# Writing the causal mask into the decay rows on GpSimd instead of adding it in PSUM on TensorE

### Which function is being tuned?

```python
# batch 2, heads 8, seq 576, head_dim 64
scores = scale * q @ k.T
cum = cumsum(log(clip(f, 1e-4, 1)), axis=-1)
decay = cum[:, :, :, None] - cum[:, :, None, :]
scores = where(causal_upper, -1e9, scores + decay)
attn = softmax(scores)
out = attn @ v
# then: x = heads side by side; out = moe2(moe(x))
```

### What was edited?

For pair 0 nothing changes but the names of the tiles. From pair 1 on, each of the four wide query tiles has a decay region of its own, W = 128, 256, 384, 512 columns for both heads, loaded by one DMA each. When all six DMAs of a pair have landed, GpSimd overwrites the diagonal 128x128 blocks of each region (both heads in one instruction) with 1e30 above the diagonal, four instructions a pair, and VectorE waits for a count of them (`c_masked`). TensorE's two mask products of these tiles go. The last tile of a pair keeps its mask product and its decay row, in a buffer of its own (`cbj`). A pair's decay loads are now 128, 256, 384 and 512 columns for two heads on 128 partitions, and the two loads of 576 columns on 64 partitions.

```diff
+OFF = [sum(W[0:t]) for t in range(LAST)]
...
-        cb = sb("cb", [P, 2, 3, S], F32, att)
+        cbt = sb("cbt", [P, 2, 2, sum(W[0:LAST])], F32, att)
+        cbj = sb("cbj", [P, 2, S], F32, att)
...
             def load_decay(p):
                 if p >= 2:
                     sp.wait_ge(maxed, UNITS * (p - 1))
-                sp.dma_start(cb[:, p % 2, 0:2, :], c_dram[2 * p:2 * p + 2, :].partition_broadcast(P)).then_inc(c_in[p % 2], 16)
+                for t in range(LAST):
+                    sp.dma_start(cbt[:, p % 2, :, OFF[t]:OFF[t] + W[t]],
+                                 c_dram[2 * p:2 * p + 2, 0:W[t]].partition_broadcast(P)).then_inc(c_in[p % 2], 16)
                 for hh in range(2):
-                    sp.dma_start(cb[64 * hh:64 * hh + 64, p % 2, 2, :],
+                    sp.dma_start(cbj[64 * hh:64 * hh + 64, p % 2, :],
                                  c_dram[2 * p + hh:2 * p + hh + 1, :].partition_broadcast(64)).then_inc(c_in[p % 2], 16)
...
+            for p in range(1, PAIRS):
+                pool.wait_ge(c_in[p % 2], 96 * ((p + 1) // 2))
+                for t in range(LAST):
+                    diagonal = cbt[:, p % 2, :, OFF[t] + Q0[t]:OFF[t] + W[t]]
+                    g.affine_select(out=diagonal, in_=diagonal, compare_op=ALU.is_ge, fill=MASK, base=0,
+                                    pattern=[[0, 2], [-1, P]], channel_multiplier=1).then_inc(c_masked, 1)
...
                     for hd in range(2):
                         r = slice(64 * hd, 64 * hd + 64)
-                        mm(bank(hd, W[t]), q_t[r, p % 2, qs], k_t[r, p % 2, 0:W[t]], start=True, stop=False)
-                    for hd in range(2):
+                        last = mm(bank(hd, W[t]), q_t[r, p % 2, qs], k_t[r, p % 2, 0:W[t]], start=True, stop=(p >= 1))
+                    for hd in range(2 if p == 0 else 0):
                         last = mm(bank(hd, P, Q0[t]), ident_b[:], mask_b[:], start=False, stop=True)
...
-                elif t == 0 and hd == 0:
-                    dve.wait_ge(c_in[p % 2], 48 * ((p + 1) // 2))
+                elif p >= 1 and t < LAST and hd == 0:
+                    dve.wait_ge(c_masked, LAST * (p - 1) + t + 1)
+                elif p >= 1 and t == LAST:
+                    dve.wait_ge(c_in[p % 2], 96 * ((p + 1) // 2))
                 if n >= 3:
                     dve.wait_ge(pt_ps, units_to(n - 3))
+                at = OFF[t] if p >= 1 and t < LAST else 0
                 if t < LAST:
-                    to, src, c = sc[:, n % 3, hd, 0:W[t]], bank(hd, W[t]), cb[:, p % 2, hd, 0:W[t]]
+                    to, src, c = sc[:, n % 3, hd, 0:W[t]], bank(hd, W[t]), cbt[:, p % 2, hd, at:at + W[t]]
```

More of the change, by code:

```diff
@@ L106, in program @@
         pt2 = sb("pt2", [P, 2, NT, G2], F32, att)
-        spare = sb("spare", [P, 7424], F32, att)
+        spare = sb("spare", [P, 4608], F32, att)
         q_nat = sb("q_nat", [P, 2, NT, P], F32, att)
@@ L174, in program @@
         f_steps, f_log = sem("f_steps"), sem("f_log")
+        c_masked = sem("c_masked")
         c0_ps, c0_a, c0_v, c0_joint = sem("c0_ps"), sem("c0_a"), sem("c0_v"), sem("c0_joint")
@@ L461, in _ @@
             for hh in range(2):
-                g.tensor_copy(cb[64 * hh:64 * hh + 64, 0, 2, :], cb[64 * hh:64 * hh + 64, 0, hh, :]).then_inc(c0_joint, 1)
+                g.tensor_copy(cbj[64 * hh:64 * hh + 64, 0, :], cbt[64 * hh:64 * hh + 64, 0, hh, 0:S]).then_inc(c0_joint, 1)
                 pool.wait_ge(c0_joint, hh + 1)
+            for p in range(1, PAIRS):
[4 more added lines that the diff above has]
+                                    pattern=[[0, 2], [-1, P]], channel_multiplier=1).then_inc(c_masked, 1)
             pool.wait_ge(consts, 1)
@@ L864, in first_sums @@
                 act.wait_ge(c0_ps, 1 if a == 0 else 2)
-                A.activation(cb[:, 0, 0, a:b], bank(4, b - a), ACT.Copy).then_inc(c0_a, 1)
+                A.activation(cbt[:, 0, 0, a:b], bank(4, b - a), ACT.Copy).then_inc(c0_a, 1)
             first_sums(0, 256)
@@ L1070, in first_sums @@
                 dve.wait_ge(c0_ps, 1 if a == 0 else 2)
-                V.tensor_copy(cb[:, 0, 1, a:b], bank(5, b - a)).then_inc(c0_v, 1)
+                V.tensor_copy(cbt[:, 0, 1, a:b], bank(5, b - a)).then_inc(c0_v, 1)
             first_sums(0, 256)
@@ L1087, in maximum @@
                     dve.wait_ge(c0_joint, 2)
-                elif t == 0 and hd == 0:
-                    dve.wait_ge(c_in[p % 2], 48 * ((p + 1) // 2))
+                elif p >= 1 and t < LAST and hd == 0:
+                    dve.wait_ge(c_masked, LAST * (p - 1) + t + 1)
+                elif p >= 1 and t == LAST:
+                    dve.wait_ge(c_in[p % 2], 96 * ((p + 1) // 2))
                 if n >= 3:
                     dve.wait_ge(pt_ps, units_to(n - 3))
+                at = OFF[t] if p >= 1 and t < LAST else 0
                 if t < LAST:
-                    to, src, c = sc[:, n % 3, hd, 0:W[t]], bank(hd, W[t]), cb[:, p % 2, hd, 0:W[t]]
+                    to, src, c = sc[:, n % 3, hd, 0:W[t]], bank(hd, W[t]), cbt[:, p % 2, hd, at:at + W[t]]
                 else:
-                    to, src, c = sc[:, n % 3].rearrange("p h c -> p (h c)")[:, 0:S], bank(0, S), cb[:, p % 2, 2, :]
+                    to, src, c = sc[:, n % 3].rearrange("p h c -> p (h c)")[:, 0:S], bank(0, S), cbj[:, p % 2, :]
                 V.tensor_tensor_reduce(out=to, in0=src, in1=c, scale=1.0, scalar=3.0e38, op0=ALU.add, op1=ALU.min,
```

### Where does the old version spend its time?

How to read it: one execution, slowest core, us unless ns; L and a number is a source line. 1 busy time by engine, 2 the same in 40 slices (tenths; PEclk the granted TensorE clock), 3 DMA queues, 4 the chain that set the end, 5 groups by cost and what they waited for, 6 DMA issues and landing times. The chain is left out here.

```text
span 535.9 us, 8995 instructions
## 1 busy us (share of the span) xinstructions
PE 523.9 (98%) x3366; PEld 455.5 (85%) x3366; DVE 318.0 (59%) x655; ACT 286.5 (53%) x579; POOL 35.1 (7%) x53
## 2 busy tenths in 40 slices
PE   8999999999999999999999999999999999999994
PEld 4566666667899999999999999899999999999993
DVE  4556666769656988865747474866434443354341
ACT  4677777756646786563636273666333333333340
POOL 5000000000722000000000000000002000020002
PEclk9999999999999999999999999999999999999998
DMA  5967674100688466556263622543001000010001
GB/s 116 249 164 212 194 227 136 24 1 1 218 290 305 136 214 220 199 190 236 78 236 83 234 79 79 158 124 112 0 2 59 2 0 1 0 60 1 0 2 59
DMA packets 51100, 63.01 MB, mean 118 GB/s; under 512 B 30512, under 2 KB 30544, under 8 KB 51056
## 3 DMA queue, kind: packets, MB, share of 16 engines
q1 hardware_dynamic: 48448, 57.38, 34.2%
q0 software_dynamic: 1520, 4.75, 2.4%
q10 hardware_dynamic: 1088, 0.30, 0.3%
HBM read 57.65 MB, written 4.77 MB: 116 GB/s over the span
## 5 line engine op out<-in xcount | busy, mean ns | idle before, releaser
L303 DVE TENSOR_TENSOR slot<-stage,slot 128x1024 fp32r<-128x1024 f32 x80 | 95.7, 1221 | 15.7 <-ACT slot L296 15.4
L1033 ACT ACTIVATE act_t<-ps,half 128x384 f32<-128x384 f32 x48 | 27.9, 581 | 108.9 <-PE ps L809 108.9
L296 ACT ACTIVATE slot<-stage 128x1024 fp32r<-128x1024 f32 x80 | 81.8, 1053 | 5.2 <-DMA stage<-in_moe_w_dram 3.3
L1394 DVE SCALAR_TENSOR_TENSOR act_t<-act_t 128x384 f32<-128x384 f32 x48 | 26.8, 558 | 91.1 <-ACT act_t L1033 91.1
L807 PE MATMUL ps<-y_t,slot 128*128 128x384 f32 x192 | 64.8, 338 | 0.0
L809 PE MATMUL ps<-y_t,slot 128*128 128x384 f32 x192 | 64.6, 336 | 0.0
L808 PE MATMUL ps<-y_t,slot 128*128 128x384 f32 x192 | 64.4, 336 | 0.0
L818 PE MATMUL ps<-slot,g_t 128*128 128x512 f32 x144 | 56.7, 394 | 0.7 <-DVE g_t L1387 0.7
L819 PE MATMUL ps<-slot,g_t 128*128 128x512 f32 x144 | 56.6, 393 | 0.0
L820 PE MATMUL ps<-slot,g_t 128*128 128x512 f32 x144 | 56.0, 389 | 0.0
L990 ACT ACTIVATE hid<-ps 128x288 fp32r<-128x288 f32 (+3 forms) x64 | 24.7, 386 | 54.0 <-PE ps L749 53.8
(11 more groups left out here) (193 smaller groups left out, 1077.1 us busy)
## 6 DMA issues: line engine op xcount, KB each, us to landing
stage<-in_moe_w_dram SPq DMA_DIRECT2D x32, 1024.0 KB, 5.4
cb<-c_scratch SPq DMA_DIRECT2D x7, 576.0 KB, 4.6
stage<-in_moe_w_in_dram SPq DMA_DIRECT2D x6, 512.0 KB, 3.8
stage<-in_moe_w_out_dram SPq DMA_DIRECT2D x6, 512.0 KB, 3.6
x_sorted<-x_scratch SPq DMA_DIRECT2D x9, 258.0 KB, 4.6
q_nat<-in_q_dram SPq DMA_DIRECT2D x16, 128.0 KB, 2.6
v_nat<-in_v_dram SPq DMA_DIRECT2D x16, 128.0 KB, 2.5
cb<-c_scratch SPq DMA_DIRECT2D x14, 144.0 KB, 4.9
```

The source lines that it names most:

```text
L296: nc.scalar.activation(s[:, 0, at], stages[n_buf][:, at], ACT.Copy).then_inc(w_hi, 1)
L303: nc.vector.tensor_tensor(s[:, 1, at], stages[stage_of(g)[0]][:, at], s[:, 0, at].bitcast(F32), ALU.subtract).then_inc(w_lo, 1)
```

### How long did it take before?

| | before |
|---|---|
| time, median of 3 | 537.65 us |
| profiled execution's own time | 537.88 us |
| its span | 535.9 us |
| PE busy | 523.9 us (98%) |
| VectorE / ScalarE busy | 318.0 / 286.5 us |
| GpSimd (POOL) busy | 35.1 us (7%) |
| first and last L1096 | 13.7 and 113.0 us |
| L558, 128 columns bf16, in the attention | x64, 9.1 us, mean 224 ns |
| GpSimd affine_select of 128x128, in the prologue | 0.29, 0.29 and 0.69 us |
| decay loads before the last pair | 576 KB x1 and 144 KB x2 a pair |

### What happened to the run time?

New time over old: 1.028, so slower.

The changed kernel took 552.75 us (median of 4 runs, 551.95 to 552.96) against 537.71 us for the kernel before in the same comparison. The ratio is 1.028, with a 95% interval from 1.0262 to 1.0297: slower by 15.0 us. The forecast was 534.8 us.

The account below looks back on a forecast made before the run. The prediction took TensorE to bound the attention, busy 12.98 of 13.00 us in a pair's stretch. It summed 537.65 - 3.4 + 0.6 = 534.85 us and predicted 534.8 us, range 533.0 to 538.5 us.

Parts of the forecast that it names:

- the slack of a pair's load: Attention, pair 4's decay load: some 6.6 us between landing and first use, of which the added work uses 5.4 us.
- the term for the start: Start of attention: first expert weights and decay rows of pair 1 or 2 may come late once, costing 0.6 us.
- three more issues: DMA queue, each pair: three added DMA issues at 0.50 us take 1.5 us, within the load's slack.
- The rival: Attention loads: small packets fill DMA engines, VectorE waits about 1.5 us in four to five pairs, about 540.5 us; slower 0.15.
- The gain: TensorE's queue in attention: two mask products leave each of 28 tiles, saving 0.12 us a tile, 3.4 us.
- GpSimd's step: Attention: four affine_selects a pair on idle GpSimd; the first mask takes about 0.6 us of the load's slack.
- The stages behind the attention: After the attention: they start from its result and move with it; no size of their own.
- the first load of expert weights: Start of attention, DMA engines busy 0.85 of the time: may come late once, part of the 0.6 us taken off.

### Why was the prediction wrong?

**What the loss is.** The change replaces one load of 576 KB a pair, in rows of 4608 bytes, by four loads of 1280 KB in rows of 512 to 2048 bytes, all partitions reading the same few rows of HBM. With these loads alone, TensorE's mask kept and GpSimd left out, the kernel took 558.2 us, 20.9 us above the kernel before, and VectorE waited 15.9 us for them in six pairs, as long as it waits in the changed kernel. With the loads of before, and GpSimd making the masked regions out of the loaded row, it took 535.4 us. So the cause of the measured outcome is the loads: they land after VectorE and TensorE need them. Two thirds of the loss arise at the start: the first tile of pair 3 began at 59.68 us in place of 49.94, 9.7 us of the 15.4 by which pair 7 was late.

**The step that failed: the slack of a pair's load, and the term for the start.** The prediction let a load have 6.6 us of slack and let it use 5.4: 1.5 us of issues, 704 KB at the mean of 216 GB/s, and the first mask. For pair 4 the price came out nearly right. From the first issue to the start of the mask it took 12.2 us, where the whole load had taken 7.7, and the mask took 0.5 us: 5.1 us more. The slack did not. The 5.5 us to landing was the median of six pairs' first DMA, while that of pair 4 took 6.4 us, and the use waits for the last of three DMAs, which landed at 59.0 us with the use at 63.45: 4.4 us. In addition the SyncE queue, whose issues take longer under the new loads, reached the load 0.7 us later after the pair before (2.1 us in place of 1.4). 5.8 us against 4.4 is the 1.4 us by which pair 4 followed pair 3 later than before (14.9 us in place of 13.5).

For the start, where the prediction said that it is tightest, it took off 0.6 us once. Measured were 9.7 us to pair 3. The load of pair 1 took 11.8 us from its issue to the mask, where the whole load had taken 5.3: 6.5 us more, not the 4.8 of the sum, since its bytes, the old ones too, came at a lower rate (1568 KB in 11.8 us is 136 GB/s, 864 KB in 5.3 us 167). And the queue reached the load of pair 2 at 32.39 us, before at 25.53, so VectorE used it at 44.19 in place of 36.61 us. That a late load delays the issue of the next ones stood nowhere in the sum.

**What about the loads costs it.** One property at a time nearly vanishes in the slack: 704 KB more in long rows cost 1.8 us, the old bytes in rows of 576 bytes cost nothing (537.3 us, with as many DMA packets as the changed kernel), three more issues cost nothing (537.3 us). Together they cost 20.9 us. With the same sizes and rows read from 128 distinct places it was 7.6 us (545.0 us, runs from 542.5 to 548.1), so some 13 us belong to reading one place many times in short rows (or to that tensor's place; the run doesn't separate the two). With all bytes of the change in rows of 10,240 bytes the changed kernel took 542.3 us in place of 552.75. In both, nothing more was lost from pair 3 on. The Trainium skill, "DMA: Bandwidth & Descriptors", section "Specifications", puts the smallest transfer for full rate at 512 bytes. The trace doesn't agree for these broadcasts at the start of the attention: from 14 to 18 us, rows of 512 to 2048 bytes of one place came at 144 GB/s on the mean, those of distinct places at 253 and the long rows of before at 264 (other loads included). Over longer stretches it shows no such gap: 255 GB/s from 63 to 76 us in the changed kernel.

**The rival was named, and given too little.** The strongest way to the other side was described as it happened, small packets, late rows, VectorE waiting in several pairs, but at 1.5 us in four to five pairs, 540.5 us, and with a chance of 0.15. It was 15.9 us in six pairs, the longest 5.3 us. The late issues told above made it dearer, and so did the clock. While TensorE stood for 4.9 us in pair 2 its granted clock fell from 1.00 to 0.50 (2.4 to 1.2 GHz), and it worked through the next 3 us at that rate:

```profile
38.00:43.00 5.00, 1.90 (x20) 1.30 (x14) 0.42 (x1) 1.24 (x3) 0.00 (x0) 0.86 0.95 252
43.00:45.00 2.00, 0.24 (x2) 0.24 (x4) 0.81 (x5) 0.47 (x2) 1.35 (x4) 0.50 0.89 153
45.00:48.00 3.00, 3.00 (x14) 2.22 (x14) 1.45 (x6) 0.74 (x3) 0.14 (x1) 0.50 0.73 144
48.00:50.00 2.00, 2.00 (x12) 0.93 (x12) 0.71 (x3) 2.00 (x7) 0.00 (x0) 0.89 0.95 371
```

The third number from the end of a row is the granted clock. It fell once more behind the wait of pair 6 (0.87 from 102 to 115 us). The Trainium skill, "TensorE: Matmul & The Clock Gate", section "Part 1: The HAM clock gate", describes the half rate as the state of an idle TensorE; the trace agrees, with 0.50 in the later part of the wait and behind it.

**The gain was over-sized as well.** The prediction took 0.12 us of TensorE's queue for each of 28 tiles, 3.4 us. With the products left out and nothing else changed the kernel took 536.1 us, 1.15 us less. In the first tile of a pair the transposes do start 0.12 us earlier behind the scores, but 0.04 us comes back in them, and in the 256-column tile TensorE then waits 0.24 us for VectorE's copy of the probabilities, which the mask had covered. A pair gets 0.22 us shorter, not 0.48.

**What was right.** GpSimd's step costs nothing that can be seen: without it, and without any mask, the changed kernel took 555.4 us (552.4 to 559.4), no less than the change. Three more issues cost nothing by themselves. The stages behind the attention moved with it, 20.7 us from the last pair to the routing's first mask, 20.8 before. And the first load of expert weights did come late once, by 3.2 us for ScalarE, as the prediction feared.

**What the idea is worth.** With the loads of before and the regions built by GpSimd from the loaded row (3.6 us a pair on an idle engine), the kernel took 535.4 us, 0.9965 of the kernel before (0.9952 to 0.9977).

### What carries over to other kernels?

When an edit cuts one long load into several, price the whole load anew at the rate of its new form, from a stretch of the trace where such rows move, and not only the added bytes at a mean rate; above all where many partitions read the same short row. Count slack from the landing of the last transfer that the use waits for, pair by pair and not from a median, and price the first pairs by themselves: there the queue is fullest, and what is late delays the issue of what follows. Where a copy in another layout is needed on the chip, an idle engine can make it in SBUF from data that has landed. TensorE products that leave a queue should be priced with the next wait behind them, not by their place alone.

### What did the hardware show that I had not expected?

- Reads of the same rows by all partitions were slow at the start when the rows were short: 95 to 176 GB/s at 512 to 2048 bytes from 14 to 18 us, where distinct rows (of another tensor) moved at 201 to 342 GB/s. Rows of 576 bytes of the same place began alike, at 119 GB/s.
- During these loads the DMA engines' share was 0.30 to 0.46 and the queue was nevertheless held up: two joint loads took 2.35 us to issue in place of 1.11 us. The share alone doesn't show such a limit.
- Costs of loads don't add here: +1.8, 0 and 0 us by themselves, 20.9 us together, since each alone is taken up by some 4 us of slack.
